# Attention, routed experts and a bilinear layer in one kernel: larger weight transfers, shares loaded ahead of them, a sum written by the first expert, and folding begun four steps later

## The chip, the cores and the metric

The kernel runs as one program on one core of a Trainium2 chip. The metric is the device time of one execution in microseconds (us). The engines work side by side: PE multiplies matrices, ACT and DVE copy, activate and combine, POOL does element-wise work and reductions over partitions, SP issues most of the transfers. Each takes its instructions in the order written and waits on semaphores for the others.

## The reference

Three layers follow each other. All arrays are float32.

```python
for t in range(S):                       # B, H, S, D = 4, 8, 768, 48
    y[:, :, t] = einsum('bhd,bhde->bhe', q[:, :, t], state)
    v_old = einsum('bhde,bhd->bhe', state, kt)
    state = state + bt * einsum('bhd,bhe->bhde', kt, vt - v_old)
x = y as (3072, 384)
P = exp(x @ w_gate - max); 8 times: P /= P.sum(1); P /= P.sum(0); P *= N / E
for e in range(8):                       # w1[e]: 384 x 1024, w2[e]: 1024 x 384
    out += P[:, e:e + 1] * (maximum(x @ w1[e], 0) @ w2[e])
result = ((out @ v1) * (out @ v2)) @ v3 @ v_out
```

## The kernel before, in words

**Attention** (`attention`, L57). The 768 steps are done in six groups, g = 0 to 5, of two chunks (c = 0, 1) of 64 steps. The function `body` of each engine does one group. On PE a body is: the products of state and keys for c = 0; `compose` (L685), which waits for the inverted blocks of the group (`inv_ready`, given by DVE in `give_blocks`, L535); "write" products with `t_turned`; outputs y; state updates; `turn_x` (L702), which transposes y into x; the same again for c = 1; then `queries(g + 1)` and `keys(g + 2)`, eight blocks each, of which four are transposes copied by ACT (`copy_turned`) and four are wide products that PE begins only after all four copies (L669, L681). DVE inverts the blocks of group g + 1 meanwhile, in 31 steps (`invert`, L514), with the subtractions for the writes at steps 4 to 7 and 18 to 21 and the state update of c = 0 at steps 14 to 17. POOL multiplies gates by a mask (L306) and splits x into a high and a low part (`split_x`, L283), which `logits` (L716) waits for.

**Folding.** In the same bodies v3 @ v_out is computed, in 80 units: 16 transposes of four blocks (L643), each copied out by ACT (L372), and 64 products (L652), whose eighth in each row block is copied out and stored by ACT (L379, L381). A body has up to 13 steps, numbered 0 to 12, at which PE calls `fill` and ACT calls `take`. `folds(g, step)` (L194) spreads the 80 units evenly over the 39 steps of groups 0 to 2, about two each. Steps 0 and 1 of a body stand on PE ahead of `compose`, 2 behind it, 3 behind the writes, 4 behind the outputs of c = 0. On ACT the units of steps 0 and 1 stand behind the two activations of `t_turned` (L416).

**SP in attention.** SP issues loads in a written order: keys, beta, queries and values, v3, then `w_gate` (L261), `v_out` (L262) and the keys and beta of group 2 (L263). ACT waits for `w_gate` before its first body (L468), and DVE waits for ACT's high part of it (L594) ahead of the loop. In group 5, SP loads the weights of expert 0 as 48 transfers of w1 (one for each of eight chunks and six groups of rows) and one of w2 (L234 to L241). ACT rounds them in eight pieces between the chunks c = 0 and c = 1 (L452 to L456), after a wait for all of them; POOL makes the low parts (`split_w`, L294) after x of c = 0 and ahead of x of c = 1.

**Experts** (`route`, L826). For each of 8 experts and each of 6 tiles of 512 tokens, PE does for every feature chunk f = 0 to 7 nine matmuls `make(f)` (L1047) and, two chunks later, nine `use(f - 2)` (L1061). ACT and DVE form the high and low part of the hidden tile (`hidden`, L934; `low_part`, L960). After a tile DVE multiplies the three result banks by the expert's shares in `p_wide` into the single tile `scaled` (L969), waiting for POOL, which adds it to `acc` (L905). `acc` is zeroed by POOL (L894), after the first reduction over partitions (L893). During tiles 0 and 1 of expert 0 DVE and POOL also do the eight rounds that normalise the shares (`sinkhorn`, L977); L985, L986 and so on are its steps.

The weights of the next expert come through rings of four stages. During an expert's last tile ACT rounds chunk f of w1 (L948) after `hidden(f)` and chunk f - 3 of w2 (L953), and POOL subtracts (`split1`, L909; `split2`, L914). SP's `load` (L852) refills a stage when its subtraction is done, with six transfers of w1 and one of w2 per chunk. In the loop over experts (L876) SP does chunks 0 to 3 of the next expert first, then the six share tiles (`load_shares`, L865), then chunks 4 to 7. The shares of expert 0 can be loaded when SP has stored them (`p_stored`, L875).

**Bilinear layer** (`bilinear`, L1075). It uses the same weight tiles, holding v1 and v2, and the folded v3 @ v_out.

## Time and profile before

| | |
|---|---|
| median of 3 runs | 2368.37 us (2368.09 to 2372.1) |
| the profiled execution | 2368.53 us |
| its span, first to last instruction | 2366.8 us |
| mean granted TensorE clock | 0.955 |
| PE busy | 2234.5 us, 94% of the span |
| DVE, ACT, POOL busy | 676.2, 521.6, 502.4 us |
| chain that ended last | PE 77% |

The attention stage lies at 0 to 443 us of the span, the experts at 443 to 2041, the bilinear layer behind them. In the rows further down, the first number of a timeline row is its start in us from the start of the span, the second its length; "[4.97 <-DVE ...]" is how long the engine had been idle before it and what released it. "issue" is waiting in which the profile shows no cause. The granted clock is a share of full speed, where 1.00 is 2.4 GHz and 0.50 is 1.2 GHz. In a chain "x9" is nine merged instructions.

### The profile page before, as it was taken

To read this page: it belongs to the slowest core of one execution; us is meant where nothing else is said; L and a number is where in the kernel's file an instruction comes from. 1 tells how busy PE (TensorE), PEld (TensorE's weight loads), DVE (VectorE), ACT (ScalarE), POOL (GpSimd) and SP (SyncE) were. 2 spreads that over 40 slices of the span, in tenths; PEclk is the share of its full clock that TensorE was granted. 3 is DMA by queue.
4 is the path that set the end of the run, shared out by engine and by line. 5 is a ranking of instruction groups with operands and counts; after the bars stand their busy time and mean duration, and the time that the engine had idled before them with its cause. 6 is when DMAs were issued, how large, how long until landed. Compare 5 with 4: busy or idle time off the path is not lost.

```text
span 2366.8 us, 42637 instructions
## 1 busy us (share of the span) xinstructions
PE 2234.5 (94%) x16734; PEld 1870.3 (79%) x16734; DVE 676.2 (29%) x1264; ACT 521.6 (22%) x965; POOL 502.4 (21%) x419
## 2 busy tenths in 40 slices
PE   4899888688999999999999999999999999999996
PEld 4777778577888888888888888888888888788885
DVE  6764554332222222222222222222222222311111
ACT  2333333211121121121112112112112211322221
POOL 1221122401230131131122103113012210522321
PEclk7898877798999999999999999999999999999998
DMA  9443412010020020011001002001100100100000
GB/s 150 74 73 58 63 29 68 2 41 10 8 64 4 9 60 11 9 30 36 9 12 59 9 5 62 9 9 36 31 9 18 53 9 4 53 14 13 13 19 21
DMA packets 181889, 74.95 MB, mean 32 GB/s; under 512 B 129576, under 2 KB 174632, under 8 KB 181800
## 3 DMA queue, kind: packets, MB, share of 16 engines
q1 hardware_dynamic: 179784, 68.91, 13.0%
q10 hardware_dynamic: 2016, 4.72, 0.6%
q8 instruction: 72, 1.18, 0.2%
q14 instruction: 17, 0.14, 0.0%
HBM read 67.22 MB, written 6.39 MB: 31 GB/s over the span
## 4 chain that ended last, share of the span: by engine, by line
PE 77%; DVE 1%; issue 1%; SPq 1%; DMA 0%; POOL 0%; ACT 0%; DVEq 0%; ACTq 0%; POOLq 0%
PE mbank L1047 33%; PE mbank L1061 32%; PE mbank L1218 8%; PE mbank L1233 4%; SPq L855 1%; DVE sums L985 0%; DVE x_lo L1180 0%; DMA p_wide<-p_rows 0%; POOL acc L905 0%; DMA stage<-v3o 0%; DVE scaled L969 0%; DVE h_lo L960 0%; DVE x_hi L1183 0%; SPq L857 0%; DMA p_rows<-by_token 0%
## 5 line engine op out<-in xcount | busy, mean ns | idle before, releaser
L1047 PE MATMUL mbank<-x_hi,weights 128*128 x2304 | 713.7, 391 | 25.1 <-DVE h_lo L960 23.7
L1061 PE MATMUL mbank<-h_hi,weights 128*128 128x512 f32 x2304 | 709.8, 389 | 0.0
L960 DVE SCALAR_TENSOR_TENSOR h_lo<-mbank,h_hi 128x512 fp32r<-128x512 f32 x384 | 265.5, 692 | 961.1 <-ACT h_hi L934 961.0
L1047 PEld LDWEIGHTS mbank<-x_hi,weights 128*128 128x128 f32 x2304 | 434.6, 189 | 116.7 <-issue 26.4
L934 ACT ACTIVATE h_hi<-mbank 128x512 fp32r<-128x512 f32 x384 | 229.6, 598 | 1255.2 <-PE mbank L1047 1255.2
L1061 PEld LDWEIGHTS mbank<-h_hi,weights 128*128 128x128 f32 x2304 | 433.1, 188 | 90.0
L1047 PE MATMUL mbank<-x_lo,weights 128*128 x1152 | 450.2, 391 | 0.0
L1061 PE MATMUL mbank<-h_lo,weights 128*128 128x512 f32 x1152 | 448.3, 389 | 0.0
L905 POOL TENSOR_TENSOR acc<-acc,scaled 128x512 f32 (+1 forms) x144 | 182.3, 1295 | 1122.7 <-DVE scaled L969 1083.4
L1047 PEld LDWEIGHTS mbank<-x_lo,weights 128*128 128x128 f32 x1152 | 217.5, 189 | 45.3
L1061 PEld LDWEIGHTS mbank<-h_lo,weights 128*128 128x128 f32 x1152 | 216.5, 188 | 44.9
L1218 PE MATMUL mbank<-x_lo,weights 128*128 128x512 f32 x864 | 205.5, 393 | 5.2 <-DVE x_lo L1180 3.5
L1218 PEld LDWEIGHTS mbank<-x_lo,weights 128*128 128x128 f32 x864 | 162.1, 189 | 39.7 <-DVE x_lo L1180 5.4
L969 DVE TENSOR_TENSOR scaled<-mbank,p_wide 128x512 f32<-128x512 f32 x144 | 90.8, 685 | 249.2 <-PE mbank L1061 227.7
L1127 POOL TENSOR_TENSOR h_lo<-scaled,h_hi 128x512 fp32r<-128x512 f32 x48 | 62.0, 1292 | 208.3 <-ACT h_hi L1152 208.3
L1233 PE MATMUL mbank<-x_hi,h_hi 128*128 128x384 f32 x384 | 98.0, 336 | 0.0
L1191 DVE TENSOR_TENSOR scaled<-mbank,p_wide 128x512 f32<-128x512 f32 x48 | 33.2, 692 | 215.7 <-PE mbank L1218 212.8
L909 POOL TENSOR_TENSOR weights<-stage,weights 128x384 fp32r<-128x384 f32 x64 | 64.6, 1015 | 117.7 <-ACT weights L948 117.7
L1233 PEld LDWEIGHTS mbank<-x_hi,h_hi 128*128 128x128 f32 x384 | 70.3, 188 | 2.8
L532 DVE TENSOR_TENSOR d_prob<-d_prob,prod 128x31 f32<-128x31 f32 (+15 forms) x186 | 71.8, 386 | 2.3
L527 DVE TENSOR_TENSOR prod<-l_prob,d_prob 128x31 f32<-128x31 f32 (+15 forms) x186 | 68.5, 368 | 6.4
L1233 PE MATMUL mbank<-x_hi,h_lo 128*128 128x384 f32 x192 | 64.6, 337 | 0.0
(129 smaller groups left out, 1483.8 us busy)
## 6 DMA issues: line engine op xcount, KB each, us to landing
stage<-in_moe_w_dram SPq DMA_DIRECT2D x72, 192.0 KB, 2.4
p_wide<-p_rows SPq DMA_DIRECT2D x48, 256.0 KB, 3.2
stage<-in_moe_w_dram SPq DMA_DIRECT2D x336, 32.0 KB
k_pad<-in_k_dram SPq DMA_DIRECT2D x12, 384.0 KB, 6.8
k_rows<-in_k_dram SPq DMA_DIRECT2D x24, 192.0 KB, 5.2
q_pad<-in_q_dram SPq DMA_DIRECT2D x12, 384.0 KB, 7.0
v_raw<-in_v_dram SPq DMA_DIRECT2D x24, 192.0 KB, 4.3
out_dram<-stage SPq DMA_DIRECT2D x24, 192.0 KB
```

The lines of the kernel that those rows point to most:

```text
L527: ins = dve.tensor_tensor(part, l_prob[:, j + 1:, j].unsqueeze(2).to_broadcast(shape), d_prob[:, j, 0:j + 1].unsqueeze(1).to_broadcast(sha ...
L532: step(dve.tensor_tensor(grown, grown, part, ALU.add), 2 * j + 3)
L905: pool.tensor_tensor(tile, tile, scaled[:, k], ALU.add).then_inc(added, 1)
L909: pool.tensor_tensor(w1_lo[:, f], stage1[:, f % RING], w1_hi[:, f].bitcast(F32), ALU.subtract).then_inc(low1, 1)
L934: act.activation(h_hi[:, f % RING], banks[f % 2][:], ACT.Relu).then_inc(high_h, 1)
L960: dve.scalar_tensor_tensor(h_lo[:, f % RING], banks[f % 2][:], 0.0, h_hi[:, f % RING].bitcast(F32), ALU.max, ALU.subtract).then_inc(low_h, 1)
L969: dve.tensor_tensor(scaled[:, k], banks[2 + K * s + k][:], p_wide[:, s], ALU.mult).then_inc(scaled_ready, 1)
L1047: mm = pe.matmul(banks[f % 2][:], w[:, f, rows], x[:, tile], start=first, stop=(k == K - 1 and x is x_lo))
L1061: mm = pe.matmul(banks[2 + K * s + k][:], w[:, f, cols], h[:, f % RING], start=(f == 0 and w is w2_hi and h is h_hi), stop=(f == FC - 1 an ...
L1127: pool.tensor_tensor(h_lo[:, f % RING], ab_sb[:, f % 2], h_hi[:, f % RING].bitcast(F32), ALU.subtract).then_inc(ab_low, 1)
L1218: mm = pe.matmul(bank[:], w[:, f, rows], z[:, s, k], start=first, stop=(k == K - 1 and z is z_lo))
L1233: mm = pe.matmul(banks[4 + u][:, 0:DM], h[:, f % RING, cols], w[:, f], start=(f == 0 and h is h_hi and w is u_hi), stop=(f == FC - 1 and h ...
```

## The change

- In `experts` and `route`, w1 is held by input block first: `stage1` is [K, RING, 128], and `load(e, half)` brings four feature chunks by six transfers. It waits for the low part of the fourth chunk of the half before, and is followed by the four transfers of w2. The ring's four semaphores for w1 become one.
- SP issues the first half of expert 1 before it waits for the shares, and the shares of an expert before its second half.
- Expert 0 writes share times result straight into `acc` (`scale_first`); POOL adds nothing for it, only counts (`first`), and no longer zeroes `acc`.
- In attention, w1 of expert 0 is loaded in group 4 by six transfers and w2 in group 5 by one. ACT rounds them in seven pieces at six places of group 5, and POOL subtracts two of them ahead of x of c = 0 and five behind it.
- Folding begins at step 4 of group 0 and ends at step 3 of group 3.
- `w_gate` is loaded behind `v_out` and `load_k(2)`.
- `queries` and `keys` wait for two copies ahead of the first wide product and for four ahead of the second (`queries` is changed like `keys`, shown below).

```diff
-        w_raw = nc.alloc_sbuf_tensor_at("w_raw", [128, 2, FC, DM], F32, offset=place[2] + 8 * FC * DM)
-        w_hi, w_lo = weights[:, 0:2], weights[:, 2:4]
+        w_raw = nc.alloc_sbuf_tensor_at("w_raw", [128, 2, FC * DM], F32, offset=place[2] + 8 * FC * DM)
+        w1_raw = w_raw[:, 0].rearrange("q (k m) -> q k m", k=K)
+        w_flat = weights[:].rearrange("q i f n -> q i (f n)")
+        PIECES = [(0, slice(k * F, (k + 1) * F)) for k in range(K)] + [(1, slice(i * 2 * DM, (i + 1) * 2 * DM)) for i in range(4)]
...
-        FOLD_STEPS = sum(STEPS[:FOLD_BODIES])
+        FOLD_FROM, FOLD_STEPS = 4, sum(STEPS[:FOLD_BODIES]) + 4
         FOLDS = 2 * FC + FC * FC
 
         def folds(g, step):
-            at = min(sum(STEPS[:g]) + step, FOLD_STEPS)
-            return range(FOLDS * at // FOLD_STEPS, FOLDS * min(at + 1, FOLD_STEPS) // FOLD_STEPS)
+            at = sum(STEPS[:g]) + step - FOLD_FROM
+            first, end = (min(max(i, 0), FOLD_STEPS - FOLD_FROM) for i in (at, at + 1))
+            return range(FOLDS * first // (FOLD_STEPS - FOLD_FROM), FOLDS * end // (FOLD_STEPS - FOLD_FROM))
...
+                if nxt and not nxt2:
+                    sp.wait_ge(made, at_t(g) + COMPOSE)
+                    for k, rows, src in feature_rows(w1[0]):
+                        sp.dma_start(w1_raw[rows, k], src).then_inc(w1_loaded, 16)
                 if not nxt:
-                    sp.wait_ge(upd_done, TURNS * g)
                     sp.wait_ge(made, at_q(g) + TURN)
                     sp.wait_ge(inv_ready, 2 * g + 2)
-                    for f in range(FC):
-                        for k, rows, src in feature_rows(w1[0][:, f * 128:(f + 1) * 128]):
-                            sp.dma_start(w_raw[rows, 0, f, k * 128:(k + 1) * 128], src).then_inc(w_loaded, 16)
-                    sp.dma_start(w_raw[:, 1], w2[0].rearrange("(f p) n -> p f n", p=128)).then_inc(w_loaded, 16)
+                    sp.dma_start(w_raw[:, 1].rearrange("q (f n) -> q f n", f=FC), w2[0].rearrange("(f p) n -> p f n", p=128)
+                                 ).then_inc(w2_loaded, 16)
...
+            sp.dma_start(v_out_sb[:], v_out.rearrange("(m p) n -> p m n", p=128)).then_inc(vo_loaded, 16)
+            load_k(2)
             for k, rows, src in feature_rows(w_gate):
                 sp.dma_start(gate_raw[rows, k], src).then_inc(gate_loaded, 16)
-            sp.dma_start(v_out_sb[:], v_out.rearrange("(m p) n -> p m n", p=128)).then_inc(vo_loaded, 16)
-            load_k(2)
...
             def split_w(i):
-                m, fs = i % 2, slice(i // 2 * 2, i // 2 * 2 + 2)
+                m, part = PIECES[i]
                 pool.wait_ge(w_high, i + 1)
-                pool.tensor_tensor(w_lo[:, m, fs], w_raw[:, m, fs], w_hi[:, m, fs].bitcast(F32), ALU.subtract).then_inc(w_low, 1)
+                pool.tensor_tensor(w_flat[:, 2 + m, part], w_raw[:, m, part], w_flat[:, m, part].bitcast(F32), ALU.subtract
+                                   ).then_inc(w_low, 1)
 
             def body(g, par, nxt, nxt2):
                 pool.wait_ge(inv_ready, 2 * g + 2)
                                        ALU.mult).then_inc(masked, 1)
                 if g > 0:
                     split_x(g - 1, 1)
-                split_x(g, 0)
                 if nxt:
+                    split_x(g, 0)
                     values(g + 1, 1 - par)
                 else:
-                    for i in range(FC):
+                    for i in range(2):
+                        split_w(i)
+                    split_x(g, 0)
+                    for i in range(2, len(PIECES)):
                         split_w(i)
                     split_x(g, 1)
...
+            def high_w(g, pieces):
+                if g < GROUPS - 1:
+                    return
+                for i in pieces:
+                    m, part = PIECES[i]
+                    act.wait_ge(w2_loaded if m else w1_loaded, 16 if m else 32 * PARTS)
+                    act.copy(w_flat[:, m, part], w_raw[:, m, part]).then_inc(w_high, 1)
...
+                high_w(g, (0,))
...
+                        high_w(g, (((1,), (2,)), ((4,), (5, 6)))[c][out is y])
...
-                    if c == 0 and not nxt:
-                        act.wait_ge(w_loaded, 16 * (2 * PARTS * FC + 1))
-                        for i in range(FC):
-                            m, fs = i % 2, slice(i // 2 * 2, i // 2 * 2 + 2)
-                            act.copy(w_hi[:, m, fs], w_raw[:, m, fs]).then_inc(w_high, 1)
+                    high_w(g, (3,) if c == 0 else ())
...
-                pe.wait_ge(copied, at_k(g) + TURN)
                 for j in range(WIDE):
+                    pe.wait_ge(copied, at_k(g) + TURN // 2 * (j % 2 + 1))
                     grams(at_k(g), j, par)
...
-        stage1 = sb("stage1", [128, RING, K * 128])
+        w1_hi, w1_lo = (weights[:, i].rearrange("q f n -> q (f n)").rearrange("q (k f m) -> q k f m", k=K, f=FC) for i in (0, 2))
+        w2_hi, w2_lo = weights[:, 1], weights[:, 3]
+        stage1 = sb("stage1", [128, K, RING, 128])
         stage2 = sb("stage2", [128, RING, DM])
...
-            sp.wait_ge(low1, r + 1 + FC)
-            for k, rows, src in feature_rows(w1[e][:, f * 128:(f + 1) * 128]):
-                sp.dma_start(stage1[rows, s, k * 128:(k + 1) * 128], src).then_inc(st1_loaded[s], 16)
+        def load_rest(r, s, src2):
             sp.wait_ge(low2, r + 1 + FC)
-            sp.dma_start(stage2[:, s], w2_in[e, f]).then_inc(st2_loaded[s], 16)
-
-        def load_last(r, s, f):
-            sp.wait_ge(low1, r + 1 + FC)
-            sp.dma_start(stage1[:, s].rearrange("q (k m) -> q k m", k=K), v1_in[f]).then_inc(st1_loaded[s], 32 * PARTS)
-            sp.wait_ge(low2, r + 1 + FC)
-            sp.dma_start(stage2[:, s].rearrange("q (k m) -> q k m", k=K), v2_in[f]).then_inc(st2_loaded[s], 16)
+            dst2 = stage2[:, s]
+            if len(src2.shape) == 3:
+                dst2 = dst2.rearrange("q (k m) -> q k m", k=K)
+            sp.dma_start(dst2, src2).then_inc(st2_loaded[s], 16)
+
+        def load(e, half):
+            sp.wait_ge(low1, FC * e + RING * half + RING + FC)
+            cols = slice(half * RING * 128, (half + 1) * RING * 128)
+            for k, rows, src in feature_rows(w1[e + 1][:, cols]):
+                sp.dma_start(stage1[rows, k].rearrange("q f m -> q (f m)"), src).then_inc(st1_loaded, 16)
+            for s in range(RING):
+                load_rest(FC * e + RING * half + s, s, w2_in[e + 1, RING * half + s])
+
+        def load_last(half):
+            sp.wait_ge(low1, FC * (E - 1) + RING * half + RING + FC)
+            cols = slice(half * RING * 128, (half + 1) * RING * 128)
+            sp.dma_start(stage1[:].rearrange("q k f m -> q k (f m)"), v1[:, cols].rearrange("(k p) m -> p k m", p=128)
+                         ).then_inc(st1_loaded, 32 * PARTS)
+            for s in range(RING):
+                load_rest(FC * (E - 1) + RING * half + s, s, v2_in[RING * half + s])
 
         def load_shares(e):
             with sp.Fori(0, TILES // 2) as g2:
                     sp.wait_ge(scaled_ready, 3 * TILES * e + 6 * g2 + 3 * s + 1)
                     sp.dma_start(p_wide[:, s], p_in[e, 2 * g2 + s].partition_broadcast(128)).then_inc(p_loaded[s], 16)
 
-
+        load(0, 0)
         sp.wait_ge(turned, 1)
         for a in range(4):
             sp.dma_start(p_out[a], by_token[a * 32:(a + 1) * 32].rearrange("q (b i) -> q b i", i=32)).then_inc(p_stored, 16)
         sp.wait_ge(p_stored, 64)
-        with sp.Fori(0, E - 1) as e:
-            for f in range(RING):
-                load(FC * e + f, f, e + 1, f)
+        with sp.Fori(0, E - 2) as e:
             load_shares(e)
-            for f in range(RING, FC):
-                load(FC * e + f, f - RING, e + 1, f)
-        for f in range(RING):
-            load_last(FC * (E - 1) + f, f, f)
+            load(e, 1)
+            load(e + 1, 0)
+        load_shares(E - 2)
+        load(E - 2, 1)
+        load_last(0)
         load_shares(E - 1)
-        for f in range(RING, FC):
-            load_last(FC * (E - 1) + f, f - RING, f)
+        load_last(1)
...
-        pool.memset(acc, 0.0).then_inc(acc_zero, 1)
-        pool.wait_ge(acc_zero, 1)
         with pool.Fori(0, ROUNDS) as i:
             pool.wait_ge(col_ready, i + 1)
             pool.sem_inc(waited, 1)
             pool.partition_all_reduce(sums[:, 1, 0:E], sums[:, 0, 0:E], 128, RADD).then_inc(col_all, 1)
+
+        def first(n):
+            pool.wait_ge(scaled_ready, 3 * n + K + 4)
+            pool.sem_inc(added, K)
...
+        def splits(e):
             for f in range(FC + LAG + 1):
                 if f < FC:
                     split1(e, f)
                 if f > LAG:
                     split2(e, f - LAG - 1)
+
+        with pool.Fori(0, TILES - 1) as g:
+            first(g)
+        splits(0)
+        first(TILES - 1)
+        with pool.Fori(1, E) as e:
+            pool.wait_ge(added, 3 * TILES * e + 3)
+            pool.sem_inc(waited, 1)
+            with pool.Fori(0, TILES - 1) as g:
+                add(TILES * e + g, g)
+            splits(e)
             add(TILES * e + TILES - 1, TILES - 1)
...
-                    act.wait_ge(st1_loaded[f % RING], 64 * PARTS * e + 32 * PARTS * (f // RING) + 32 * PARTS)
-                    act.copy(w1_hi[:, f], stage1[:, f % RING]).then_inc(high1, 1)
+                    act.wait_ge(st1_loaded, 64 * PARTS * e + 32 * PARTS * (f // RING) + 32 * PARTS)
+                    act.copy(w1_hi[:, :, f], stage1[:, :, f % RING]).then_inc(high1, 1)
...
+        def scale_first(g2, s):
+            n = 2 * g2 + s
+            dve.wait_ge(p_loaded[s], 16 * g2 + 16)
+            dve.wait_ge(g2_done, FC * n + FC + RING)
+            for k in range(K):
+                dve.tensor_tensor(ac[:, k, bass.ds(n * T, T)], banks[2 + K * s + k][:], p_wide[:, s], ALU.mult
+                                  ).then_inc(scaled_ready, 1)
...
-        dve.wait_ge(acc_zero, 1)
         for s in range(2):
-            scale(0, 0, s)
+            scale_first(0, s)
         with dve.Fori(1, TILES // 2) as g2:
-            tiles(0, g2)
+            tiles(0, g2, True)
...
-                            rows = slice(k * 128, (k + 1) * 128)
                             tile = bass.ds(g2 * (2 * K * T) + (s * K + k) * T, T)
                             for w, x in ((w1_hi, x_hi), (w1_lo, x_hi), (w1_hi, x_lo)):
-                                mm = pe.matmul(banks[f % 2][:], w[:, f, rows], x[:, tile], start=first,
+                                mm = pe.matmul(banks[f % 2][:], w[:, k, f], x[:, tile], start=first,
                                                stop=(k == K - 1 and x is x_lo))
```

## Rows read from the trace of the kernel before

**Rows 1.** Busy time by stretch: us, PE, PEld, DVE, ACT, POOL (records), granted clock, DMA

```profile
546.00:2041.00 1495.00, 1495.00 (x6595) 1238.25 (x6595) 338.03 (x501) 273.58 (x493) 295.33 (x262) 1.00 0.08 24
```

**Rows 2.** Timeline of PE: the two long stops of the experts' first tiles

```profile
460.59 1.22 PE L1047 MATMUL mbank<-x_hi,weights 128*128 x2 [4.97 <-DVE h_lo L960]
...
541.34 1.22 PE L1047 MATMUL mbank<-x_hi,weights 128*128 x2 [17.36 <-DVE h_lo L960]
```

**Rows 3.** Chain that ended last, 500 to 550 us: start, us, what

```profile
501.72 1.58 DMA p_rows<-by_token
...
524.46 3.60 DMA p_wide<-p_rows
...
530.53 5.67 issue
...
541.34 4.20 PE mbank L1047 x9
```

**Rows 4.** Timeline of DVE: the last low part before the shares are used

```profile
514.45 0.69 DVE L960 SCALAR_TENSOR_TENSOR h_lo<-mbank,h_hi 128x512 fp32r<-128x512 f32 x1 [3.39 <-ACT h_hi L934]
```

**Rows 5.** Timelines of POOL and DVE: the zeroing of acc, and L985 twice

```profile
449.01 7.86 POOL L894 MEMSET acc<- 128x9216 f32 x1
...
451.42 5.48 DVE L985 TENSOR_SCALAR sums<-sums 128x24 f32<-128x24 f32 x1
...
490.96 0.18 DVE L985 TENSOR_SCALAR sums<-sums 128x24 f32<-128x24 f32 x1
```

**Rows 6.** Timelines of ACT, PE and POOL in group 5

```profile
405.35 0.32 ACT L442 COPY y<-bank 128x192 f32<-128x192 f32 x1 [0.61 <-PE bank L743]
...
416.37 5.96 ACT L456 CAST weights<-w_raw 128x768 fp32r<-128x768 f32 x8 [7.74 <-DMA w_raw<-in_moe_w_dram]
...
429.79 0.32 ACT L442 COPY y<-bank 128x192 f32<-128x192 f32 x1 [1.39 <-PE bank L743]
...
422.69 0.45 PE L743 MATMUL bank<-state,q_turned 48*64 48x48 f32 x4 [10.41 <-ACT delta L445]
...
409.32 1.81 POOL L291 TENSOR_TENSOR x_lo<-x_raw,x_hi 128x768 fp32r<-128x768 f32 x1
417.27 14.17 POOL L297 TENSOR_TENSOR weights<-w_raw,weights 128x768 fp32r<-128x768 f32 x8 [6.14 <-ACT weights L456]
434.72 0.82 POOL L289 CAST x_hi<-x_raw 128x768 fp32r<-128x768 f32 x1 [3.28 <-ACT x_raw L396]
```

**Rows 7.** Timelines of SP and DVE in group 0

```profile
46.51 3.59 SPq L261 DMA_DIRECT2D gate_raw<-in_moe_w_gate_dram  x6
...
58.00 4.65 SPq L216 DMA_DIRECT2D b_raw<-in_beta_dram  x4
...
63.07 1.94 DVE L510 STREAM_TRANSPOSE l_prob<-gram 128x1024 f32<-128x1024 f32 x1
...
90.17 0.35 DVE L552 TENSOR_TENSOR state<-state,bank 112x192 f32<-112x192 f32 x1 [4.73 <-PE bank L743]
```

**Rows 8.** Timeline of PE: a wide product of group 5's queries

```profile
380.92 3.95 PE L630 MATMUL bank<-q_turned,k_turned 48*64 48x64 f32 x128 [0.68 <-ACT q_turned L343]
```

**Rows 9.** Groups by line, 0 to 443 us: the folds' products (two records each)

```profile
L652 PE MATMUL bank<-v_out_sb,v_turned 128*128 128x384 f32 x128 | 58.0, 572 | 0.6 <-issue 0.6
```

**Rows 10.** Timeline of ACT: first copy of compose in group 2, then in group 3

```profile
209.93 2.37 ACT L428 COPY gd<-bank 32x512 f32<-32x512 f32 x4 [7.75 <-PE bank L695]
...
278.04 1.17 ACT L428 COPY gd<-bank 32x512 f32<-32x512 f32 x2 [2.75 <-PE bank L695]
```

**Rows 11.** Timeline of PE: a stop while keys are being loaded

```profile
199.03 0.43 PE L621 MATMUL bank<-k_turned 48*32 48x64 f32 x6 [4.49 <-issue]
```

**Rows 12.** Timelines of POOL, SP and ACT in the last tile of expert 1

```profile
845.08 1.02 POOL L909 TENSOR_TENSOR weights<-stage,weights 128x384 fp32r<-128x384 f32 x1 [3.07 <-ACT weights L948]
...
847.82 4.29 SPq L855 DMA_DIRECT2D stage<-in_moe_w_dram  x6
...
852.16 0.60 ACT L934 ACTIVATE h_hi<-mbank 128x512 fp32r<-128x512 f32 x1 [2.67 <-PE mbank L1047]
```

More of the change, by code:

```diff
@@ L680, in queries @@
                     fill(during, 10)
-                pe.wait_ge(copied, at_q(g) + TURN)
                 for j in range(WIDE):
+                    pe.wait_ge(copied, at_q(g) + TURN // 2 * (j % 2 + 1))
                     products(at_q(g), j, par)
@@ L839, in route @@
     ordered, turned, p_stored = sem("ordered"), sem("turned"), sem("p_stored")
-    acc_zero = sem("acc_zero")
     waited = sem("waited")
-    st1_loaded = [sem(f"st1_loaded{i}") for i in range(RING)]
+    st1_loaded = sem("st1_loaded")
     st2_loaded = [sem(f"st2_loaded{i}") for i in range(RING)]
@@ L969, in scale, with tiles @@
                 dve.tensor_tensor(scaled[:, k], banks[2 + K * s + k][:], p_wide[:, s], ALU.mult).then_inc(scaled_ready, 1)
-        def tiles(e, g2):
+        def tiles(e, g2, first=False):
             for s in range(2):
@@ L974, in tiles @@
                     low_part(TILES * e + 2 * g2 + s, f)
-                scale(e, g2, s)
+                if first:
+                    scale_first(g2, s)
+                else:
+                    scale(e, g2, s)
         def sinkhorn(i, half):
@@ L1215, in make @@
                                 pe.wait_ge(z_low, K * g + k + 1)
-                            rows = slice(k * 128, (k + 1) * 128)
                             for w, z in ((wh, z_hi), (wl, z_hi), (wh, z_lo)):
-                                mm = pe.matmul(bank[:], w[:, f, rows], z[:, s, k], start=first,
+                                block = w[:, f, k * 128:(k + 1) * 128] if i else w[:, k, f]
+                                mm = pe.matmul(bank[:], block, z[:, s, k], start=first,
                                                stop=(k == K - 1 and z is z_lo))
```

18 lines of the change are left out of this document (5 added, 13 removed).

## The prediction

> **What bounds the kernel now.** I read first the busy time by stretch, then the chain of waits, then the timeline of each engine around every place where PE stands still. From 546 to 2041 us PE is busy without a gap at the granted clock 1.00 [rows 1]: 6595 matmuls in 1495 us are 0.227 us each, nine take 2.04 us and a tile of 144 takes 32.6 us. Nothing on ACT, DVE, POOL or SP is worth anything there as long as it stays in time. What can be won lies ahead of it. PE stops twice in the first tiles of expert 0, for 4.97 and 17.36 us [rows 2], and the nine matmuls after the long stop take 4.20 us in place of 2.04 [rows 3]: the granted clock has fallen to its lower level, 1.2 GHz, while PE stood still. In attention the stage is a relay between ACT, PE, DVE and POOL. There the longest stop of PE that the change touches is 10.41 us, in group 5 [rows 6]. The bilinear layer does the same work from the same weight tiles, so I cost its altered addresses at nothing.
>
> **The stop at tile 2 of expert 0.** The chain shows what fills it. The shares are stored at 503.3. SP then issues the weights of four chunks (24 transfers of w1, 4 of w2), and only at 524.46 comes the first share tile, 3.60 us in flight. DVE scales, POOL's first addition comes 5.67 us after its release, DVE waits for it since `scaled` is one tile, and the low part for PE is queued behind all that on DVE [rows 3]. After the change the share tile is issued at about 503.4 and lands at 507. DVE gets to it after the low part that ends at 515.1 [rows 4], so 8 us of cover remain. With the sum written directly there is no wait for POOL. In later tiles the same scaling costs PE nothing [rows 1]. So the whole stop goes: 17.36, and 4.20 - 2.04 = 2.16 of slow restart, together **-19.5**. Bounds: -13 if some step keeps a third of it, -20. POOL's 5.67 us, if they belong to its first ordinary instruction after the reductions, move to the low parts of expert 0's last tile. There POOL is due once in 4.08 us with 1.02 us of work, so it is level again within two chunks, and PE wants the result a tile later: nothing.
>
> **The zeroing of acc.** It runs from 449.01 to 456.87. L985, a DVE instruction of 0.18 us elsewhere, starts at 451.42 inside it and ends at 456.90 with it [rows 5]. The low part that PE needs stands behind it on DVE, and PE waits 4.97 us for it [rows 2]. Without the zeroing L985 ends 5.3 us earlier, which covers the stop. The restart after it costs about the 2.16 us seen at the other one: **-7.1**. If L985 were long for a reason of its own the gain would be 0; I take the full term, since both ends coincide within 0.03 us. The Trainium skill, page SBUF — State Buffer, section Who interferes with whom, says that a DVE tensor_scalar in a two-port mode is fully blocked while a GpSimd instruction holds the port pair they share. The trace agrees: L985 is held to the end of the zeroing. By that rule the sum has its -7.1; with the row explained otherwise it would be 7 us worse.
>
> **Expert 0's weights in group 5.** Now ACT waits 7.74 us for the 49 transfers and rounds for 5.96 us, both between c = 0 and c = 1, while PE stands 10.41 us; then c = 1 runs at the lower clock, its four output copies with gaps of 1.39 us where c = 0 has 0.61 [rows 6]. After: w1 lands a group earlier, w2 before its copy is due, and six of the seven pieces stand where ACT waits for PE or PE for nothing of ACT's. PE gains 10.41 + 4 x 0.78 = 13.5. POOL is late next: from 411.1 it has five pieces, two thirds of 14.17, that is 9.4 us, and can start on the last x at 420.6 in place of 434.72, so it allows 14.1. I take **-13.0**, half a microsecond left for ACT's pieces among the outputs. Bounds: -10.4 if the clock still falls, -14.1.
>
> **The order of loads in group 0.** `w_gate` goes behind beta's transfers. Its six issues end at about 62.7, where those of beta end now [rows 7], and the landing takes at most the 3.60 us of a share tile: 64 to 66.3. DVE's inversion begins at 63.07 now [rows 7] and waits for it, so it starts some 3 us later, and ACT's first body too. Against that, the eight units of folding ahead of DVE's state update leave PE and ACT, where DVE now waits 4.73 us for PE [rows 7]. Next late are DVE's own steps. Net -1.7, with the smaller waits **-2.0**; bounds -4.5 and +0.5.
>
> **Folding four steps later.** The nine last units, all products, move to steps 0 to 3 of group 3. One is 58.0 us / 64 = 0.91 us [rows 9]: 8.2 us, of which two products (1.8) lie under ACT's copies. Also the eighth product of row block 6 must be copied by ACT, behind its two activations, before PE starts block 7. ACT is free at 278.04 - 2.75 = 275.3 [rows 10], and PE would reach that point a little over 1 us earlier: 1.1. Sum **+7.5**. A bound from the trace: with four folds ahead of compose ACT stood 7.75 us, without 2.75 [rows 10], so at least +5 minus what DVE hides. Range +3 to +9.5. The steps of groups 1 and 2 keep two units each.
>
> **Pair waits.** PE stands 0.68 us for the fourth copy [rows 8]. It still waits for three, as its two banks demand. Only three such places are on the path and have no fold as cover, half a microsecond each: **-1.5**, bounds 0 and -3.
>
> **Transfers beside PE's instructions.** PE stopped 4.49 us with no cause shown while keys were loading [rows 11]. The change puts bursts of 1.5 MB into group 4, group 5 and the start of the experts, where there were none as dense. Bounds: 0 and 3 x 4.49. These bursts have rows of 2 KB and more, and not every burst hit a stop before, so I take **+1.5**. The Trainium skill, page Runtime: NRT & Kernel Launch, section Instruction fetch mechanics, holds that fetching instructions is mostly hidden behind issue. By that rule this term is 0 and the sum 1.5 us lower; the stop of 4.49 us speaks against leaning on it.
>
> **The halves of w1.** Now four stages refill one by one. After the change the second half is asked for only when POOL has done the fourth chunk, at 846.1 in expert 1's last tile. Six issues take 4.29 us, a flight I bound by 3.60: 854.0. ACT stands in front of chunk 4 until then, and the `hidden(5)` behind it runs at 854.5 where it ran at 852.16 [rows 12]. PE needs its low part three stretches of 2.04 us after 852.1, at 858.2; now it is there at 853.5, then at 855.8. So 2.4 us of cover remain: nothing. The rounding and the subtraction take three runs of 128 columns in place of one of 384, the same elements.
>
> **Sum**, against the profiled execution of 2368.53 us, which lies 0.2 above the median: -19.5 - 7.1 - 13.0 - 2.0 - 1.5 + 7.5 + 1.5 = -34.1, so 2334.4 us. A measurement of this kernel can tell about 0.2%, 4.7 us, from no change.
>
> **Rivals.** *(a) Attention gives little.* The clock falls in group 5 (-10.4), group 0 gives nothing, folding costs 9.5, bursts cost 4.5, pairs 0.5: -26.6 - 10.4 + 9.5 + 4.5 - 0.5 = -23.5, 2345 us. For it: the clock is fragile in this stage and `w_gate` comes late. Against: 10.41 of the stop in group 5 needs no clock. 0.12. *(b) The moved folding is free*, since more work on PE keeps the clock up, as the output gaps of 0.61 against 1.39 show [rows 6]: 2327 us. Against: steps 0 and 1 stand ahead of `compose`. 0.07. *(c) The change does not remove the long stop*, because the scaling still waits for something, the late POOL or a share tile: 19.5 back, 2354 us. The 8 us of cover speak against. 0.03. *(d) Slower: PE stops at every change of weights.* If the last of the six transfers lands more than 2.4 us after 854.0, PE stops in each of the eight last tiles and pays 2.16 us for each restart. To lose the 34.1 us, each must cost 4.3 us: a stop of 2.1, that is, a landing at 858.5, 8.1 us after the last issue. From there on the kernel is slower than before, and at 9 us of flight it is 2376 us. For it: the cover of 4.7 us is halved. Against: a share tile of 256 KB lands in 3.60 [rows 3]. 0.04.
>
> **How the numbers follow.** The forecast has 0.74. Its own terms spread it from 2326 to 2343; the range reaches to (b) and (a), 2324 to 2348, and leaves out about 0.16. Faster by over 0.2%: all but (d), 0.96; (d) splits into 0.01 within 0.2% and 0.03 slower.
>
> **What would show it.** Right: no stop of PE over 1 us between the third chunk of tile 0 and the bilinear layer; L985 at 0.18 us everywhere; ACT waiting for the stage once per expert, about 5 us, in front of chunk 4, with PE unbroken; `gate_hi` at 64 to 66 us; group 5 about 13 us shorter and group 3 about 7 longer; experts' start near 434 us. Wrong: a stop of PE in last tiles, which would be (d); group 3 unchanged, (b); outputs of c = 1 in group 5 still with gaps of 1.4 us, (a).

## The result, and the profile after

The changed kernel takes 2351.98 us (median of 4 runs, 2347.86 to 2353.51) against 2369.15 us for the kernel before on the same chip: a ratio of 0.9923, 95% interval 0.9906 to 0.994. It is faster by 17.2 us, half of the 34.1 forecast, and outside the range. The profiled execution took 2351.83 us, with a span of 2350.1.

Busy time by stretch, in the columns of [rows 1], from the same start to the end of the experts in the changed kernel:

```profile
546.00:2024.00 1478.00, 1469.72 (x6468) 1214.37 (x6466) 332.01 (x492) 268.28 (x486) 280.28 (x250) 1.00 0.08 24
```

PE was busy without a gap there before. Now 8.28 us of it are idle, so something new stops PE in a stretch that had no stop. The timeline of PE shows where; the number in brackets is the idle time before the instruction:

```profile
437.03 0.73 PE L1086 MATMUL mbank<-x_hi,weights 128*128 x2 [1.59 <-issue]
...
446.72 1.22 PE L1086 MATMUL mbank<-x_hi,weights 128*128 x2 [3.69 <-DVE h_lo L990]
...
635.00 0.72 PE L1086 MATMUL mbank<-x_hi,weights 128*128 x2 [2.02 <-DVE h_lo L990]
...
834.04 0.74 PE L1086 MATMUL mbank<-x_hi,weights 128*128 x2 [1.30 <-DVE h_lo L990]
...
1031.08 0.72 PE L1086 MATMUL mbank<-x_hi,weights 128*128 x2 [0.86 <-DVE h_lo L990]
```

Four more follow at the same place of the next experts (1228.11, 1425.01, 1622.61, 1819.78). The stops of 17.36 and 4.97 us [rows 2] are both gone. The 3.69 us are another stop, at the third chunk of tile 0, 6.0 us of matmuls after the first; in the kernel before it was 1.35 us:

```profile
451.25 0.73 PE L1047 MATMUL mbank<-x_hi,weights 128*128 x2 [1.35 <-DVE h_lo L960]
```

And there is one stop in the last tile of each of the experts 0 to 6. What ACT waits for, from 546 us to the bilinear layer (total, times, longest):

```profile
ACT weights L978 <- DMA stage<-in_moe_w_dram: 61.8, 8, 9.4
```

L978 is the copy of a block of w1 from the stage. Eight waits, one per expert, in front of the first block of the second half. The timelines of SP and ACT in the last tile of expert 0 show the issues (L876: the six transfers of w1) and the copy, the chain of waits what followed:

```profile
622.30 4.26 SPq L876 DMA_DIRECT2D stage<-in_moe_w_dram  x6
626.82 12.89 SPq L870 DMA_DIRECT2D stage<-in_moe_w_dram  x4
...
632.80 0.51 ACT L978 CAST weights<-stage 128x384 fp32r<-128x384 f32 x1 [9.38 <-DMA stage<-in_moe_w_dram]
```

```profile
632.98 0.09 issue
...
633.63 0.60 ACT h_hi L964
634.23 0.02 issue
634.25 0.70 DVE h_lo L990
634.96 0.04 issue
635.00 3.24 PE mbank L1086 x9
```

The last w1 transfer is issued by 626.6 and ACT's copy ends its wait at 632.8: 6.2 us of flight, where the prediction bounded it by the 3.60 us of a share tile. `hidden(5)` stands behind the copy and PE behind that. The nine matmuls after it take 3.24 us in place of 2.04: the granted clock is lower there. Busy time by stretch, the clock behind POOL's column:

```profile
635.00:639.00 4.00, 4.00 (x12) 3.15 (x13) 0.79 (x2) 2.07 (x6) 4.00 (x5) 0.65 0.28 73
```

From 637 to 639 it is 0.50, the lower level. After the six shorter stops (0.76 to 1.46 us) it stays at 1.00 and the nine matmuls take 2.33 to 2.37 us.

The DMA view of 621 to 641 us shows the flight (40 slices of 0.5 us; the digit is the busy share of 16 DMA engines in tenths):

```profile
DMA  0000021222322248522222200000000750075027
GB/s 0 0 0 0 0 37 70 102 90 82 102 78 102 102 117 269 196 102 102 102 102 96 94 18 0 0 0 0 0 0 15 172 206 0 12 175 206 0 40 240
```

The six transfers of 128 KB flow at 70 to 102 GB/s, and in those slices the engines are only 2 to 3 tenths busy. The peaks, in the middle and at the right, are single blocks of w2 over 128 partitions, at 172 to 269 GB/s with 5 to 8 tenths. From 629.5 to 632 us, with w1 alone, the share is 0.26 at 101 GB/s, as if only 4 of 16 engines worked for it. 768 KB at 102 GB/s are 7.7 us.

At the start of the experts the chain of waits holds the other part that missed:

```profile
436.49 7.73 issue
444.22 0.39 POOL sums L914
...
445.27 0.61 ACT h_hi L964
445.87 0.02 issue
445.90 0.70 DVE h_lo L990
446.60 0.12 issue
446.72 4.20 PE mbank L1086 x9
450.92 2.55 PE mbank L1100 x9
```

The zeroing is gone and L1026, the L985 of before, takes 0.18 us at 446.88 and not 5.48 [rows 5]. But POOL's first reduction comes 7.2 us after the experts' first matmul; in the kernel before it came 4.8 after (448.75 and 443.91). Now the second expert's weights are moving beside it. That is the stop that grew from 1.35 to 3.69 us.

### The profile page after: what moved, and what is told of

The parts are those of the page before. It is cut to its first block, busy times and chain, and to the rows that moved or that the text cites. A ratio compares the mean times of both kernels' runs of the same rounds, so it can differ in the third digit from the quotient of the medians.

```text
span 2350.1 us, 41693 instructions
## 1 busy us (share of the span) xinstructions
PE 2236.3 (95%) x16734; PEld 1870.0 (80%) x16734; DVE 667.6 (28%) x1264; ACT 520.3 (22%) x964; POOL 472.0 (20%) x399
## 4 chain that ended last, share of the span: by engine, by line
PE 75%; DMA 2%; issue 1%; SPq 1%; DVE 1%; ACT 1%; POOL 0%; ACTq 0%; DVEq 0%; POOLq 0%
PE mbank L1086 32%; PE mbank L1100 31%; PE mbank L1257 8%; PE mbank L1272 4%; DMA stage<-in_moe_w_dram 2%; SPq L876 1%; POOL weights L932 0%; DVE h_lo L990 0%; ACT h_hi L964 0%; DVE x_lo L1219 0%; DMA stage<-v3o 0%; ACT weights L978 0%; ACT x_hi L1198 0%; ACT x_lo L1182 0%; DVE stage L1235 0%
## 5 line engine op out<-in xcount | busy, mean ns | idle before, releaser
L928 POOL TENSOR_TENSOR acc<-acc,scaled 128x512 f32 (+1 forms) x126 | 160.2, 1299 | 1009.2 <-DVE scaled L1007 1009.2
L1007 DVE TENSOR_TENSOR scaled<-mbank,p_wide 128x512 f32<-128x512 f32 x126 | 79.3, 685 | 205.8 <-PE mbank L1100 205.8
L932 POOL TENSOR_TENSOR weights<-stage,weights 128x384 fp32r<-128x384 f32 x64 | 64.7, 1017 | 237.7 <-issue 130.3
L1230 DVE TENSOR_TENSOR scaled<-mbank,p_wide 128x512 f32<-128x512 f32 x48 | 33.2, 692 | 215.7 <-PE mbank L1257 212.8
L937 POOL TENSOR_TENSOR weights<-stage,weights 128x384 fp32r<-128x384 f32 x64 | 64.4, 1018 | 9.7 <-ACT weights L983 9.7
```

What stands on the lines that cost most here:

```text
L928: pool.tensor_tensor(tile, tile, scaled[:, k], ALU.add).then_inc(added, 1)
L932: pool.tensor_tensor(w1_lo[:, :, f], stage1[:, :, f % RING], w1_hi[:, :, f].bitcast(F32), ALU.subtract).then_inc(low1, 1)
L937: pool.tensor_tensor(w2_lo[:, f], stage2[:, f % RING], w2_hi[:, f].bitcast(F32), ALU.subtract).then_inc(low2, 1)
L1007: dve.tensor_tensor(scaled[:, k], banks[2 + K * s + k][:], p_wide[:, s], ALU.mult).then_inc(scaled_ready, 1)
```

## Experiments

To compare kernels whose attention takes differently long I use the length of the experts in the profiled execution, from their first matmul to the first product of the bilinear layer that waits for its own low part: 1601.0 us before, 1590.5 in the changed kernel. In kernels with the same experts it agreed within 1.4 us. Behind it all kernels have 321.8 to 323.7 us left. Times are medians against the kernel before on the same chip (2367.5 to 2370.0 us), with the 95% interval of the ratio.

**1. Block by block again.** On the changed kernel:

```diff
-            sp.wait_ge(low1, FC * e + RING * half + RING + FC)
-            cols = slice(half * RING * 128, (half + 1) * RING * 128)
-            for k, rows, src in feature_rows(w1[e + 1][:, cols]):
-                sp.dma_start(stage1[rows, k].rearrange("q f m -> q (f m)"), src).then_inc(st1_loaded, 16)
             for s in range(RING):
+                r = FC * e + RING * half + s
+                f = RING * half + s
+                sp.wait_ge(low1, r + 1 + FC)
+                for k, rows, src in feature_rows(w1[e + 1][:, f * 128:(f + 1) * 128]):
+                    sp.dma_start(stage1[rows, k, s], src).then_inc(st1_loaded[s], 16)
...
```

> The changed kernel with its w1 blocks loaded one by one again (24 transfers of 32 KB for a half in place of 6 of 128 KB, each block as soon as its own slot is split), all else of the change kept. Theory A, the halves come late: the period of an expert falls from about 197.1 us back to 195.9, the stops of PE in the last tiles (0.76 to 2.02 us each) go, and the time falls by 8 to 12 us, to 2340 to 2344. Theory B, the stops are the price of the shares being loaded ahead of the weights, or of the copy in its new layout: they stay and the time is within 2 us of 2352. Theory C, the larger number of transfers costs time beside PE's instructions: the time is over 2353.

Measured: 2335.21 us (2330.72 to 2337.01), ratio 0.986 (0.9844 to 0.9875). That is 16.8 us under the changed kernel, more than Theory A asked for. PE's stops in the last tiles are gone, the experts take 1573.5 us, and ACT still waits at the same copy, but 19 times and for 3.7 us at most:

```profile
ACT weights L979 <- DMA stage<-in_moe_w_dram: 46.5, 19, 3.7
```

The surplus lies at the start, which experiment 6 prices. Here SP paces 32 KB transfers, and POOL's first reduction came 4.6 us after the first matmul, PE's stop was 1.13 us.

**2. The same six transfers, other source rows.** Each half of a stage reads 64 rows one behind the other in place of 4 groups of 16; bytes, partitions, count and waits stay. The rows of w1 then stand in another order, so this kernel's output is another one, as is that of experiments 3 and 4.

```diff
-            for k, rows, src in feature_rows(w1[e + 1][:, cols]):
-                sp.dma_start(stage1[rows, k].rearrange("q f m -> q (f m)"), src).then_inc(st1_loaded, 16)
+            for k in range(K):
+                for h in range(2):
+                    sp.dma_start(stage1[HEADS[h], k].rearrange("q f m -> q (f m)"),
+                                 w1[e + 1][k * 128 + h * 64:k * 128 + h * 64 + 64, cols]).then_inc(st1_loaded, 16)
```

> The changed kernel with the same six transfers of 128 KB and 64 partitions for a half, but each reads 64 rows of w1 that lie one behind the other in place of four groups of 16 (the rows of w1 of experts 1 to 7 then stand in another order, so the output is another one; the work is the same). Theory A1, a transfer whose slowest dimension counts 4 moves on 4 of the 16 DMA engines, which is why 768 KB take some 7.5 us at 102 GB/s with a DMA share of 0.2: here the slowest dimension counts 64, the share goes to 0.5 and more, the last one lands under 3 us after its issue, ACT's wait in the last tile falls from 9 us to 4 or less and the time falls by 6 to 11 us, to 2341 to 2346. Theory A2, 64 partitions are the limit, or the pieces of 2 KB: nothing changes, 2352 within 1.5, share still 0.2.

Measured: 2336.32 us, ratio 0.9857 (0.984 to 0.9875), the experts 1574.1 us, no stop in the last tiles. That is below the 2341 to 2346 foreseen, since the start gained too: PE's stop there was 1.70 us. 64 partitions or 2 KB pieces were not the limit; the form of the source was. The DMA view of 621 to 641 us, and ACT's wait:

```profile
DMA  0000367847658800000003810370067000796657
GB/s 0 0 0 0 45 213 168 234 127 270 189 188 228 301 3 0 0 0 0 0 0 74 261 58 0 86 273 34 0 77 289 28 0 16 152 221 193 213 131 221
```

```profile
ACT weights L980 <- DMA stage<-in_moe_w_dram: 28.3, 8, 5.2
```

**3 and 4. Eight groups, two groups.** The same six transfers, each from `w1[e + 1][:, cols].rearrange("(g t r) m -> t g r m", t=6, g=G)` with G = 8 and G = 2.

> The changed kernel with six transfers of 128 KB and 64 partitions for a half, each reading 8 groups of 8 rows (the rows of w1 of experts 1 to 7 stand in another order, so the output is another one; the work is the same). Theory A1 (a transfer moves on as many DMA engines as its slowest dimension counts, up to 16, at 25.5 GB/s each): 8 engines, 204 GB/s, about the rate at which they are issued (128 KB every 0.6 to 0.7 us), so the time is like that of 64 rows in a row, 2334 to 2340, with ACT waiting 28 to 36 us in all at the copies of w1. Theory A2' (any source in groups is slow, whatever their number): 2350 to 2354, ACT waiting 62 us.

> The same with 2 groups of 32 rows for a transfer. Theory A1: 2 engines, 51 GB/s, 768 KB take 15.4 us in place of 7.7, the last one lands some 7.7 us later than in the changed kernel in each of seven last tiles and PE stops for nearly all of it: 50 to 65 us more, 2400 to 2417, with a DMA share near 0.12 while they flow. Theory A2' (the number of groups does not matter, or longer rows of groups are better): 2340 to 2354.

Measured: with 8 groups 2335.69 us, ratio 0.9858 (0.9837 to 0.9878), experts 1574.05, in the foreseen 2334 to 2340. With 2 groups 2416.69 us, ratio 1.0203 (1.0187 to 1.022), in the foreseen 2400 to 2417, with seven stops of 8.4 to 10.3 us. For 8 groups ACT waited 42.6 us in all, above the 28 to 36 foreseen, though PE lost nothing by it. The DMA view of 621 to 641 us with 8 groups (first half of the slices), then with 2 (its six transfers are issued from 624.96 to 632.46):

```profile
DMA  5443544875310000000770076007513434345458
GB/s 127 152 148 127 119 164 193 161 252 161 135 37 0 0 0 0 0 0 0 89 289 15 0 129 258 6 18 187 204 20 98 156 119 139 135 147 152 152 177 254
```

```profile
DMA  0000000000010111111111111111167111111111
GB/s 0 0 0 0 0 0 0 0 0 0 12 4 12 45 49 49 49 49 49 49 57 49 49 49 53 53 49 49 53 173 266 44 57 49 49 49 49 57 49 49
```

The plateaus are 49 GB/s for 2 groups, 102 for 4 and 119 to 164 for 8 (there SP's issue, 4.66 us for the six, sets the pace), at a busy share of 1, 2 and 3 to 5 tenths: with 2 and 4 groups some 25 GB/s and a sixteenth of the engines for each group. Bytes, partitions, length of the rows and number of transfers were the same in all three, so the size of the slowest dimension of the source sets share and rate. The Trainium skill says the same in DMA: Bandwidth & Descriptors, section Why a DMA increments its semaphore by 16 and not by 1: the number of engines of a DMA is the largest one up to 16 that divides the slowest dimension of both access patterns. The trace agrees, with those rates.

**5. Two blocks at a time.** The half loaded as 2 x 6 transfers of 64 KB, the first six once two blocks are split.

```diff
-            sp.wait_ge(low1, FC * e + RING * half + RING + FC)
...
+            for b in range(2):
+                sp.wait_ge(low1, FC * e + RING * half + 2 * b + 2 + FC)
+                cols = slice((half * RING + 2 * b) * 128, (half * RING + 2 * b + 2) * 128)
+                for k, rows, src in feature_rows(w1[e + 1][:, cols]):
+                    sp.dma_start(stage1[rows, k, 2 * b:2 * b + 2].rearrange("q f m -> q (f m)"), src).then_inc(st1_loaded[b], 16)
...
```

> The changed kernel with each half of w1 loaded as two transfers' worth of two blocks (12 transfers of 64 KB), the first six as soon as two blocks are split. Theory A (the halves come late because all four slots must be split before the load starts, and then flow for 7.5 us): blocks 4 and 5 start some 6 us earlier and hold half the bytes, so the stops go: 2340 to 2344. Theory B (the stops have another cause): within 2 us of 2352.

Measured: 2333.28 us, ratio 0.9852 (0.9834 to 0.9869), experts 1574.05, below the 2340 to 2344 foreseen as the stop at the start fell to 1.65 us too. The source still has 4 groups, but the load starts 6 us sooner: at 616.21 in the last tile of expert 0, where the changed kernel has 622.30. So either remedy is enough, more engines or an earlier start.

**6. Nothing beside POOL's first reduction.** `sp.wait_ge(exp_ready, 1)` ahead of `load(0, 0)`, halves as in the change.

> The changed kernel with the first transfers of the second expert's weights held back until ACT has taken the exponentials, so that nothing moves beside POOL's first reduction. Theory A (POOL's first reduction comes 7.2 us after the first matmul of the experts in place of 4.8 because these transfers run beside the fetch of its code, and PE stops 3.7 us for it): the reduction comes within 5.3 us of the first matmul, the stop falls under 2 us, and the time falls by 2 to 4 us, to 2348 to 2350. Theory B (the reduction is late for another reason, the zeroing having had no part in it): it stays at 7 us and the time within 1.5 us of 2352.

Measured: 2343.88 us, ratio 0.9891 (0.9877 to 0.9905). The reduction came 4.95 us after the first matmul and PE's stop was 1.47 us, as Theory A has it. The gain in time, 8.1 us, is at least twice its estimate. In the experts it is 6.3 us (1584.2 against 1590.5): 2.2 of the stop itself, 2.4 in the restart up to the first late half (9 matmuls in 2.34 us, not 4.20), 1.6 behind it. The rest lies in the attention, whose code is the same, and is put down to its scatter. The stops of the late halves stayed, 0.63 to 1.93 us, 8.2 in all, and with what follows them cost 1584.2 - 1573.5 = 10.7 us. Timeline of POOL:

```profile
445.81 0.38 POOL L915 PARTITION_ALL_REDUCE sums<-sums  x1 [11.83 <-issue]
```

Between first matmul and reduction it took 4.6 to 5.8 us with nothing beside it, with block loads, with pairs of blocks, with 64 rows and with 8 groups. It took 7.1 to 7.3 in all kernels whose first load is six transfers of 128 KB with 4 or 2 groups. So it is not traffic as such that goes with POOL's delay, and not 4 groups alone, as the pairs have them too: these are twelve transfers of 64 KB, issued in 6.9 us and not six in 3.7. From 436.4 to 444.2 us the DMA view of the changed kernel has one packet of the kind "instruction" (0.02 MB) among 613 of data. That POOL's code stood behind the weights on those engines is possible and was not shown. With 2 groups the weights take twice as long as with 4 and the reduction came no later, which a plain queue behind all of them does not explain.

**7. On the kernel before: order of SP alone.** `load_shares(e)` ahead of the next weights, and four blocks loaded before `turned`.

> The kernel before with one part of the change alone: the shares of an expert are loaded ahead of the next weights, and blocks 0 to 3 of the second expert before the shares are turned; transfers, zeroing and folding as before. Theory: the stop of 17.4 us at the third tile goes and the time falls by 17 to 20 us, to 2349 to 2352; from the transfers beside POOL's first reduction up to 2 us are given back. Rival: the stop only moves, as the store and load of the shares take as long without the weights ahead of them: under 5 us gained, above 2364.

Measured: 2354.75 us, ratio 0.9949 (0.9936 to 0.9963), 13.9 us gained, where 17 to 20 were expected; the experts take 1587.2. The long stop shrank to 4.02 us and is now POOL's. Chain of waits:

```profile
513.32 1.89 DVE scaled L974 x3
...
515.70 5.37 issue
521.08 2.19 POOL acc L910 x2
...
525.45 0.69 DVE h_lo L965
526.14 0.12 issue
526.26 3.44 PE mbank L1052 x9
```

POOL needs 5.37 us to its first ordinary instruction, as in [rows 3], and DVE waits for it.

**8. Then with the first expert writing the sum.** The same, without the zeroing and with `scale_first`.

> The kernel before with two parts of the change: the shares loaded ahead of the weights, and the first expert writing the sum with no zeroing; transfers block by block, attention as before. b1_order (the first part alone) had a stop of PE of 4.99 us at 459 and one of 4.02 us at 526 behind POOL's first additions. Theory A, both stops come from the zeroing and from adding where writing would do: they go, the experts take 1570 to 1573 us from first to last matmul against 1583.7 in b1_order, and the time falls by 9 to 13 us to 2342 to 2346. Theory B, as in the changed kernel, where the stop was only smaller by 2.4 us: 2350 to 2353.

Measured: 2339.32 us, ratio 0.9872 (0.9858 to 0.9886), below the 2342 to 2346 of Theory A; experts 1573.8 us (1570.3 from first to last matmul, in its range of 1570 to 1573). One stop of 1.41 us is left at the start. The two parts together gain 27.2 us in the experts.

**9. Folding from the first step again** (`FOLD_FROM = 0` on the changed kernel).

> The changed kernel with the folding of v3 begun at the first step again. Theory A, the prediction's term: the four steps moved out of group 0 cost 7.5 us in group 3 and gave up to 5 back in group 0, so the first matmul of the experts comes 2 to 8 us earlier than 437.0 and the time falls to 2344 to 2350. Theory B, the folding is hidden work either way: within 1.5 us of 2352. Theory C, it stands in the way of group 0, as the change has it: 2354 to 2358.

Measured: 2351.94 us (6 runs), ratio 0.9926 (0.9913 to 0.9938), the same as the changed kernel: Theory B. DVE's first transpose of the inverse runs at 204.8 and 276.2 in the groups 3 and 4 against 199.5 and 268.7 in the changed kernel, but at 337.4 against 338.9 in the last. From the inverse of group 4 to that of group 5 are 61.2 us here and 70.2 in the changed kernel: the moved folding costs 9.0 us in group 3, and the groups before give 7.4 of it back. The medians show no net effect.

**10. `w_gate` first again** on the changed kernel.

> The changed kernel with the six transfers of w_gate ahead of those of v_out and of the third group's keys again. Theory A, the prediction's term: the start of the second group's inverse comes 3 to 4 us earlier (66.8 to about 63), and PE's stops behind the late keys at about 199 us are back with about 3 us, so the time stays within 2 us of 2352. Theory B, only the delay counts: 2348 to 2349. Theory C, only the keys count: 2355 to 2357.

Measured: 2349.45 us, ratio 0.9917 (0.9903 to 0.9931): 2.5 us less than the changed kernel, between the theories A and B, but the runs of the two overlap (2346.27 to 2351.47 and 2347.86 to 2353.51). Timelines of DVE, two lines of the changed kernel and then two of this one:

```profile
66.58 0.33 DVE L609 TENSOR_TENSOR gate_lo<-gate_raw,gate_hi 128x24 fp32r<-128x24 f32 x1 [3.42 <-ACT gate_hi L483]
66.83 1.98 DVE L524 STREAM_TRANSPOSE l_prob<-gram 128x1024 f32<-128x1024 f32 x1
...
62.91 0.15 DVE L609 TENSOR_TENSOR gate_lo<-gate_raw,gate_hi 128x24 fp32r<-128x24 f32 x1
62.98 1.91 DVE L524 STREAM_TRANSPOSE l_prob<-gram 128x1024 f32<-128x1024 f32 x1
```

In this kernel the transpose starts at 62.98, 3.9 us sooner. At the next three inverses its lead is 1.9 to 2.5 us, at the last 5.5 (333.4 against 338.9). The late keys that I thought it would bring back did not come: PE's stop there is 1.53 us, 1.37 in the changed kernel and 4.49 before [rows 11].

**11 and 12. The best parts together:** pairs of blocks with `w_gate` first, and then also with the folding from the first step.

> e5_pairs (two transfers' worth of two blocks) and the six transfers of w_gate ahead of v_out's and the third group's keys again. The two gains lie in different parts of the time, so Theory A: they add, 2333.3 less the 2.5 of e6_gate (its first expert matmul even came 6.4 us earlier) gives 2327 to 2331. Theory B, the gate's order was within the scatter of the attention part: 2332 to 2334.

> e7_pairs_gate with the folding begun at the first step again, as in the kernel before. Theory A, with the gate first the folding only moves time between groups (as e4_fold0 had it): within 1.5 us of e7_pairs_gate. Theory B, with v_out after the gate the first folding waits for it, or the third group's keys come late again: 2 to 6 us more than e7_pairs_gate. Theory C, the prediction's term of 7.5 us for the moved folding shows now: 3 to 7 us less.

Measured: 2331.78 us, ratio 0.9852 (0.9837 to 0.9867), and 2331.66 us, ratio 0.9845 (0.9832 to 0.9858). They are as fast as one another, 20 us under the changed kernel and 36 under the one before. Of the gate's gain 1.5 us show, within the scatter (2329.83 to 2333.85), so whether it adds to experiment 5 is not settled.

## Why the prediction was half right

**The halves of w1: the step that failed.** It was costed at nothing with 2.4 us of cover, by a flight of at most 3.60 us taken from a share tile. That tile is one transfer over 128 partitions. A transfer of `feature_rows` has 4 groups of rows as its slowest dimension, moves on 4 engines at 102 GB/s, and six of them queue there: ACT's copy starts 6.2 to 6.9 us after the last issue in the experts 0 to 5. The prediction left room for 6.0 us (3.60 and 2.4). The room was smaller too: PE is due 7.65 us after the last issue and resumes 2.20 after the copy's start, which leaves 5.4, and in expert 0, where POOL is later, 4.2.

The stops of the last tiles cost 10.7 us (experiment 6 against experiment 1), 8.2 of them idle. The same transfers cost 6.3 us at the start, for which the prediction had only a share of its 1.5 us for bursts: together 17.0 us of experts' length, and 16.8 us of time in experiment 1. This is rival (d) in mechanism, in seven tiles of eight (the last expert's weights come in one transfer over 128 partitions), with a price short of making the kernel slower. Its 2.16 us for each restart were too many: the nine matmuls lose 1.20 us in expert 0 and 0.3 in the others, where the granted clock stays at 1.00. The bound on the flight was wrong in kind: the nearest row was of another access pattern.

**Stop at tile 2 and zeroing** (-19.5 and -7.1, together -26.6). Right: with halves that cost nothing the experts shrink from 1601.0 to 1573.8 us, 27.2. Alone, the order gives 13.8 of it and the direct writing the other 13.4; the prediction counted POOL's late first addition in the first term, and it goes only with the second. The stop at tile 2 went wholly in the changed kernel. The zeroing's hold on DVE and its stop of 4.97 us went too, as the 0.18 us of L1026 shows. What was lost again there is in another stop, the one behind POOL's first reduction.

**Expert 0's weights in group 5** (-13.0). Mechanism right, size smaller. From the last inverse's first transpose to the first matmul of the experts, three kernels with the old attention take 106.3 to 109.8 us (mean 108.3), seven with the new one 96.3 to 99.5 (mean 98.4): -9.9. In the two profiles of the kernel before and the changed one it is 109.8 and 98.1, -11.7. The outputs of c = 1 keep the gaps of 0.61 that c = 0 has, and the granted clock is 1.00 from 416 to 424 us, where the kernel before has 0.54 from 421 to 435. What is late next is POOL, as the prediction named it, but later: the low part of the first x began at 415.90 and not 409.32 [rows 6], of which 4.8 us are the later start of the whole group. So the five pieces were through at 427.3 and PE waited for the last x:

```profile
417.67 5.90 POOL L301 TENSOR_TENSOR weights<-w_raw,weights 128x1024 fp32r<-128x1024 f32 x3
423.76 3.57 POOL L301 TENSOR_TENSOR weights<-w_raw,weights 128x768 fp32r<-128x768 f32 x2 [0.19 <-ACT weights L423]
427.28 0.81 POOL L293 CAST x_hi<-x_raw 128x768 fp32r<-128x768 f32 x1
```

**Group 0, folding, pair waits** (-2.0, +7.5, -1.5: +4.0 together). Up to the last inverse the same kernels take 335.5 and 340.1 us in the mean, +4.7, so the sum was right. Part of it came out as booked. Taken from one inverse's first transpose to the next, in the mean of the same kernels: `w_gate` delays the second inverse by 5.0 us (3.8 in the two profiles; booked with 3), group 0 behind it is 4.7 shorter, which pays that back (booked with 4.7), and group 3 is 8.5 longer, for a term of 7.5. The groups 1 and 2 are 2.0 and 2.1 us shorter, where the prediction had only the pair waits. Experiment 9 says where most of that comes from: with the folding at its old place they are 71.6 and 71.4 us, in the changed kernel 67.9 and 69.2. So the moved folding nets nothing over all groups, while the prediction booked no gain for it in groups 1 and 2, where each step keeps its two units. Why they gain is open, and the pair waits were not tried alone.

**Transfers beside PE's instructions** (+1.5). In the bursts of the last tiles PE has no stop without a cause shown. In group 5 it has two, of 1.46 and 0.84 us (391.37 and 394.95), beside the transfer of w2, while the one of 4.49 us [rows 11] shrank to 1.37. The term was not priced by itself, and in group 5 its size stays open. At the start of the experts, which it also named, the burst cost the 6.3 us above.

The sum by what was measured: experts -27.2 + 17.0, attention -5.2, in all -15.4 us, against -16.7 us of span and -17.2 in the medians. The attention of the seven kernels, whose code is the same, ends from 436.3 to 440.9 us, and the rest lies within that scatter.

## What to carry to other kernels

Before transfers are merged into fewer and larger ones, look at the slowest dimension of the source: a large transfer with a small one runs on few DMA engines. Its low busy share beside a flat rate in the DMA view gives it away, and a row of a transfer with another pattern is no bound for its flight. A ring that refills slot by slot starts early; asking for half a ring at once gives that start away, so count the cover from the first free slot to the last landing. And look beside such a burst for engines that load nothing themselves: here POOL's first reduction came later with it, for a reason that stays open.

## What the runs showed of the hardware beyond what was expected

- Loads of weights from SP's queue: about 49, 102 and 119 to 164 GB/s with 2, 4 and 8 groups as the slowest dimension, and 151 in the mean with 64 rows (622.5 to 626 us of experiment 2), for the same bytes and partitions. ACT's copy starts 11.1 to 11.7, 6.2 to 6.9, 3.2 to 3.7 and 2.1 to 2.3 us after the last issue.
- SP's issue of six such transfers took 3.7 to 4.7 us with 64 rows, 8 or 4 groups, and 7.4 to 7.5 with 2, so there the backlog held up the issuing engine too.
- POOL's first reduction of the experts came some 2 us later beside six transfers of 128 KB with 2 or 4 groups, and no later beside 8 groups or 64 rows.
- A stop of PE of 2.02 us was followed by nine matmuls in 3.24 us (granted clock 0.65 over 4 us), one of 3.69 by 4.20 (0.50), and one of 1.47 by 2.34 (1.00), in place of 2.04. After one of 2.29 us, in the first tile of experiment 7, the granted clock was 1.00, so the length of the stop alone does not tell.
- POOL's first ordinary instruction after a row of reductions started 5.37 us after its release, a second case beside the 5.67 of [rows 3].
